# Splitting a batch's first activation tile in two parts, eleven feature tiles and then one

## What was changed

For the first token tile of each batch, `high_a` and `low_a` are called twice: once for feature tiles 0 to 10, placed one step earlier than before, and once for feature tile 11. `project` waits for the second part only ahead of its last feature tile. The split of the weights for the second batch's first step, `high_w(FT)`, moves behind the first batch's last tanh, and in the second batch the parts of the first tile move from behind the last step to beside its last two. The wait `pe.wait_ge(a_done, STEPS)` ahead of `project(TPB)` is unchanged.

```diff
+        A_PARTS = [(t, lo, hi) for t in range(NT)
+                   for lo, hi in (((0, FT - 1), (FT - 1, FT)) if t % TPB == 0 else ((0, FT),))]
+        def a_parts(t, f=FT - 1):
+            return 1 + max(i for i, (t2, lo, hi) in enumerate(A_PARTS) if t2 < t or t2 == t and lo <= f)
-        def tile_steps(t):
+        def tile_steps(t, hi):
             b, c = t // TPB, t % TPB // TPC
-            return 1 + max(s for s in range(STEPS) if SEQ[s][0] // FT == b and SEQ[s][1] == c)
+            return 1 + max(s for s in range(STEPS) if SEQ[s][0] // FT == b and SEQ[s][0] % FT < hi and SEQ[s][1] == c)
...
             def project(t, after=()):
-                pe.wait_ge(a_split, t + 1)
...
                 for f in range(FT):
+                    if (t, f) in [(t2, lo) for t2, lo, _ in A_PARTS]:
+                        pe.wait_ge(a_split, a_parts(t, f))
...
-            def high_a(t):
-                act.wait_ge(a_done, tile_steps(t))
+            def high_a(t, part=0):
+                n = a_parts(t, 0) + part
+                _, lo, hi = A_PARTS[n - 1]
+                act.wait_ge(a_done, tile_steps(t, hi))
...
-                act.activation(ah[t % 2][:, :, :], acts[:, :, tokens(t)], ACT.Copy).then_inc(a_high, 1)
+                act.activation(ah[t % 2][:, lo:hi, :], acts[:, lo:hi, tokens(t)], ACT.Copy).then_inc(a_high, 1)
...
             high_wo(8, 9)
+            high_a(0)
             tanh(s + 5)
-            high_w(FT)
             high_wo(10, 11)
+            high_a(0, 1)
             tanh(s + 6)
             assert s + 6 == SPB - 1
-            for t in range(TPB):
+            high_w(FT)
+            for t in range(1, TPB):
                 high_a(t)
...
-            high_a(TPB)
+                if i == SPB - 3:
+                    high_a(TPB)
+                if i == SPB - 2:
+                    high_a(TPB, 1)
+
             high_a(TPB + 1)
...
             for i in range(1, 7):
+                if i == 5:
+                    low_a(0)
                 gate(s + i)
-                if i == 6:
-                    low_a(0)
                 gated(s + i)
                 if i < 6:
                     low_wo(2 * i - 1)
-                    if i == 5:
-                        low_wo(2 * i + 1)
+                if i == 5:
+                    low_a(0, 1)
+                    low_wo(2 * i + 1)
             low_a(1)
...
             for i in range(SPB):
                 s = SPB + i
+                if i == SPB - 2:
+                    low_a(TPB)
                 gate(s)
                 gated(s)
+                if i == SPB - 2:
+                    low_a(TPB, 1)
...
-            low_a(TPB)
             low_a(TPB + 1)
```

More of the change, by code:

```diff
@@ L1237, in high_expert @@
                 if m == PIECES1:
-                    act.wait_ge(a_split, NT)
+                    act.wait_ge(a_split, len(A_PARTS))
                 act.wait_ge(st_in[m % STAGES], 16 * (m // STAGES + 1))
@@ L1480, in gated, with low_a @@
                 if s == SPB:
-                    dve.wait_ge(a_split, TPB)
+                    dve.wait_ge(a_split, a_parts(TPB - 1))
                 dve.scalar_tensor_tensor(out=acts[:, n % FT, c * CH:(c + 1) * CH], in0=u[:, :], scalar=0.5,
                                          in1=place_of(s, 1), op0=ALU.mult, op1=ALU.mult).then_inc(a_done, 1)
-            def low_a(t):
-                dve.wait_ge(a_high, t + 1)
-                dve.tensor_tensor(al[t % 2][:, :, :], acts[:, :, tokens(t)], ah[t % 2][:, :, :].bitcast(F32),
+            def low_a(t, part=0):
+                n = a_parts(t, 0) + part
+                _, lo, hi = A_PARTS[n - 1]
+                dve.wait_ge(a_high, n)
+                dve.tensor_tensor(al[t % 2][:, lo:hi, :], acts[:, lo:hi, tokens(t)], ah[t % 2][:, lo:hi, :].bitcast(F32),
                                   ALU.subtract).then_inc(a_split, 1)
```

## What the kernel has to compute

```python
def _moe_ref(x, w_gate, w_val, w_out):      # x 1536 x 512, d_ff 1536
    g = x @ w_gate
    silu = g * (1.0 / (1.0 + np.exp(-g)))
    val = x @ w_val
    return (silu * val @ w_out).astype(np.float32)
```

## Baseline

| what | us |
|---|---|
| median of three runs | 612.35 |
| lowest and highest run | 609.36 to 615.41 |
| the profiled execution's own time | 612.99 |
| its span in the trace | 611.2 |
| TensorE busy (its products) | 571.3 |
| VectorE busy | 222.6 |
| ScalarE busy | 213.7 |
| GpSimd busy | 191.5 |

### Its profile

The page is one execution under the profiler, slowest core; times in us unless marked ns, Lnnn a source line. Parts: engine busy times, 40 slices in busy tenths (PEclk is TensorE's granted clock), DMA queues, the critical chain, the costliest instruction groups (busy, mean ns, idle before and its releaser), DMA issues.

```text
span 611.2 us, 10139 instructions
## 1 busy us (share of the span) xinstructions
PE 571.3 (93%) x3722; PEld 504.6 (83%) x3723; DVE 222.6 (36%) x430; ACT 213.7 (35%) x397; POOL 191.5 (31%) x163
## 2 busy tenths in 40 slices
PE   7764999999999899999999989998899999999993
PEld 6543989898999688899999988887788888888882
DVE  3644554455435433113622242317592004600000
ACT  4544544444445211023222233231044433443341
POOL 4013430332267400013133306000155545654542
PEclk9977999999999899999999999999999999999998
DMA  9899955221325120011222014300375113211110
GB/s 211 138 191 218 211 93 117 53 78 45 105 73 168 36 69 35 34 35 36 70 69 67 3 68 156 103 18 35 134 240 161 34 51 138 77 43 51 35 53 19
DMA packets 87363, 54.64 MB, mean 89 GB/s; under 512 B 46552, under 2 KB 77272, under 8 KB 87321
## 3 DMA queue, kind: packets, MB, share of 16 engines
q1 hardware_dynamic: 85000, 46.72, 30.7%
q0 software_dynamic: 2320, 7.34, 3.6%
HBM read 46.56 MB, written 6.55 MB: 87 GB/s over the span
## 4 chain that ended last, share of the span: by engine, by line
PE 86%; DMA 4%; SPq 3%; DVE 2%; issue 2%; ACT 1%; POOL 0%; POOLq 0%; ACTq 0%
PE ps L850 11%; PE ps L852 11%; PE ps L851 11%; PE ps L1057 8%; PE ps L1059 8%; PE ps L1058 8%; PE ps L865 6%; PE ps L867 5%; PE ps L866 5%; PE ps L752 2%; PE ps L801 2%; DMA vw<-vsum 2%; PE ps L1080 2%; PE ps L893 2%; SPq L433 2%
## 5 line engine op out<-in xcount | busy, mean ns | idle before, releaser
L850 PE MATMUL ps<-xTh,wh 128*128 128x384 f32 x384 | 132.8, 346 | 0.0
L852 PE MATMUL ps<-xTh,wl 128*128 128x384 f32 x384 | 128.8, 335 | 0.0
L851 PE MATMUL ps<-xTl,wh 128*128 128x384 f32 x384 | 128.4, 334 | 0.0
L653 POOL TENSOR_TENSOR wl<-wraw,wh 128x1024 fp32r<-128x1024 f32 x24 | 59.3, 2469 | 192.9 <-ACT wh L1197 192.9
L850 PEld LDWEIGHTS ps<-xTh,wh 128*128 128x128 f32 x384 | 72.1, 188 | 2.5 <-issue 1.1
L851 PEld LDWEIGHTS ps<-xTl,wh 128*128 128x128 f32 x384 | 72.2, 188 | 0.0
L852 PEld LDWEIGHTS ps<-xTh,wl 128*128 128x128 f32 x384 | 72.1, 188 | 0.0
L1210 ACT ACTIVATE th<-ps 128x384 f32<-128x384 f32 x48 | 23.6, 492 | 120.2 <-PE ps L852 120.2
L865 PE MATMUL ps<-woh,ah 128*128 128x512 f32 x144 | 58.1, 403 | 5.0 <-DVE al L1487 2.7
L1473 DVE SCALAR_TENSOR_TENSOR u<-th,ps 128x384 f32<-128x384 f32 x48 | 26.6, 553 | 83.6 <-ACT th L1210 83.6
L867 PE MATMUL ps<-woh,al 128*128 128x512 f32 x144 | 56.7, 394 | 0.0
(11 more groups left out here) (193 smaller groups left out, 890.9 us busy)
## 6 DMA issues: line engine op xcount, KB each, us to landing
staged<-in_moe_w SPq DMA_DIRECT2D x24, 512.0 KB, 4.2
wraw<-in_moe_w_gate SPq DMA_DIRECT2D x24, 256.0 KB, 3.1
wraw<-in_moe_w_val SPq DMA_DIRECT2D x24, 256.0 KB, 3.4
vw<-in_v SPq DMA_DIRECT2D x20, 192.0 KB, 5.5
kraw<-in_k SPq DMA_DIRECT2D x12, 256.0 KB, 5.1
qraw<-in_q SPq DMA_DIRECT2D x12, 256.0 KB, 5.2
vraw<-in_v SPq DMA_DIRECT2D x6, 512.0 KB, 6.5
woraw<-in_moe_w_out SPq DMA_DIRECT2D x12, 256.0 KB, 4.4
```

The source lines that it names most:

```text
L653: pool.tensor_tensor(wl[:, r, :, :], wraw[:, r, :, :], wh[:, r, :, :].bitcast(F32), ALU.subtract)\
L850: pe.matmul(o, wh[:, n % 2, part, col], xTh[b][:, t, tok], start=(t == 0), stop=False)
L851: pe.matmul(o, wh[:, n % 2, part, col], xTl[b][:, t, tok], start=False, stop=False)
L852: mm = pe.matmul(o, wl[:, n % 2, part, col], xTh[b][:, t, tok], start=False, stop=(t == KT - 1))
```

## Expected

TensorE was taken to set the time where the change acts. Gains of 2.7 + 1.6 + 1.65 = 5.9 us gave 606.4 us; with half a microsecond allowed for losses, 606.8 us was predicted, range 604.0 to 610.8.

## On the chip

Change in run time: -1.1%.

The changed kernel took 606.51 us (median of six runs, 605.11 to 607.89) and the kernel before, run beside it, 613.22 us (median of six, 609.36 to 616.83). The ratio is 0.9885, 95% interval 0.985 to 0.992: 7.1 us by the ratio (4.9 to 9.2), 6.7 us by the medians. The profiled execution took 605.11 us, its span is 603.3 us.

The account below looks back on a forecast made before the run.

Parts of the forecast that it names:

- Idle time at seam one: Between batch one's last gate step and first output product: TensorE should lose its whole 2.67 us of idle time.
- Slow clock at seam one: First nine output products after seam one: the granted clock of 0.50 costs 1.6 us, rounded up, which should go.
- Seam two: Batch two's first output products should start near 363.6 instead of 365.24, 1.65 us sooner.
- the floor: At seam two, products still wait for the last gated write, which ends at 363.47.
- after seam two, at full clock: Behind seam two, seven products take 1.70 us at full clock, so nine would take about 2.2 us.
- The half microsecond allowed for losses: Half a microsecond allowed for small losses; what follows the seams is bound by TensorE and moves with it.
- The cost on VectorE: About 0.2 us by which the eleven tiles' low part outlasts VectorE's idle time, before a gate nobody waits for.
- The way to the other side: Early low part meets GpSimd's copies, stretches, delays gates at both seams and costs the clock again: 614 us.
- The chances: Whole kernel: 0.42 faster by over 1%, 0.54 within 1%, 0.04 slower by over 1%.

## Afterwards

### Why the prediction was right, and by how much it was short

**The main cause.** The kernel became 6.7 us faster (613.22 to 606.51 us, ratio 0.9885, interval 0.985 to 0.992) because TensorE, which bounds this part, stands idle for less time between a batch's last gate step and its first output product. That place is called a seam; there is one in each batch. The first output products want the first token tile's high and low part, and most of that work was moved in front of the seam, into time when ScalarE and VectorE had nothing to do. The idle time went from 2.67 us to none at the first seam and from 2.36 to 0.65 us at the second, and with the first went the slow clock that followed it. Each seam was treated alone. Dividing and advancing only the first batch's tile, with the weights' split moved, gave 4.1 us (2.0 to 6.3); doing so only for the second batch's tile gave 3.2 us (1.3 to 5.1). Filling both seams with useless products, which keeps the clock full but starts nothing sooner, gave only 1.9 us (0.6 to 3.3). So the larger part of the gain is the idle time itself: 2.83 and 1.71 us in the profiles, 4.5 us together.

**Idle time at seam one, forecast 2.7 us.** It measured 2.83 us, from the distance between the last gate product and the first output product, 3.01 us before and 0.18 after. Right.

**Slow clock at seam one, forecast 1.6 us.** It measured 1.63 us: nine output products took 3.71 us before and 2.08 after. The prediction's own rows gave 1.5 us (3.71 less 2.2) and were rounded up, so the close match is partly luck. The cause was forecast as the idle time ahead of them, and the profiles bear it out. With ten identity products put into the seam, and the projection starting no sooner, the granted clock behind it was 1.00; a second kernel filled in the same way at both seams shows 1.00 there as well, where both profiles with this seam unchanged show 0.50. The times of the filled kernel resolve less: 1.8 us faster, interval 0.0 to 3.6. The Trainium skill, in "TensorE: Matmul & The Clock Gate", section "Part 1: The HAM clock gate", says that recent activity of the array sets its clock, with two levels of 1.2 and 2.4 GHz; by that rule the traces agree, with clock readings of 0.50 and 1.00.

**Seam two, forecast 1.65 us.** The idle time lost was 1.71 us, and the floor stood where it was forecast: the products there still wait for the batch's last gated write, and that wait, 0.65 us, is what is left. The step that was incomplete is "after seam two, at full clock". It took one profile's full clock for a rule and so had no clock term there, and there is one in some executions: four profiles have 2.36 to 2.41 us of idle time at that seam, and in two of them the clock fell to 0.50 behind it, at a cost of 1.6 us each. Half of 1.6 us, as an estimate from those four, is 0.8 us, and the sum becomes 2.83 + 1.63 + 1.71 + 0.8 = 7.0 us, against 6.7 measured by the medians and 7.1 by the ratio. That this share holds over many executions is not shown.

**The half microsecond allowed for losses.** There were none to see at the seams or between them. Together with the missing clock term this can account for 5.5 us forecast and 6.7 measured, but it is not shown to: the interval of the gain, 4.9 to 9.2 us, holds 5.5 as well. The forecast of 606.8 us lies nearer to the measured 606.51 than the gain does to the measured gain, and that is luck: the forecast started from 612.35, and the kernel before took 613.22 us over six runs.

**The cost on VectorE, forecast 0.2 us before a gate that nobody waits for.** The gate follows the previous gated write at 2.65 us instead of 2.60, and TensorE shows no wait. Right, and smaller.

**The way to the other side.** It was that the early low part would meet GpSimd and stretch. The place in which it was put avoids that: eleven feature tiles took 1.61 us. But the effect is real. With GpSimd's split of the gate weights put back in its old place, the last twelfth of the low part took 2.47 us instead of 0.28, and the seam still stayed closed, because its products come 7.5 us later. Moving that split alone, with nothing divided, took the two weight copies from 4.14 to 1.28 us, cut seam one's idle time to 1.67 us, left the clock behind it full, and gave 2.4 us (0.9 to 4.0). So part of what was lost at seam one could be had without dividing anything; once the tile is divided, the move adds nothing that the trace shows.

**The chances.** 0.54 was put on a change within 1%, on a sum of 5.9 us that is 0.96% of the time; the measured 1.15% is above, but its interval, 0.8 to 1.5%, lies on both sides of that bound. With a clock term of 0.8 us the sum would have been above it.

**What stays open.** Dividing the tile was never separated from starting it earlier. A tile left whole, with both parts made as soon as the step that writes its last feature tile is done, was not run. By the profile after, that write ends at 196.92 at seam one; with 1.49 us for the whole tile's high part and 1.74 us for its low part, as in the kernel before, the low part would end near 200.2, and the first output product starts at 200.33. At seam two the same sum (from 354.16, with 1.48 and 1.75 us) ends near 357.4, about 1.2 us behind the start of the last gate. With 0.56 and 0.55 us for the gate and the gated write the floor would then move by some 0.2 us. As an estimate from these rows, most of the gain might be had without the division; what is shown is that starting the work earlier closes the seam, not that two parts are needed.

The profiles also differ where the change does nothing. The last gate product of batch one starts between 200.15 and 202.06 us, and from seam two to the end they take 244.9 to 250.5 us. The longest is 4.5 us above the kernel before, 1.6 us behind seam two, 1.5 us around the stretch from 418 to 438 us, and 1.4 us at the end; in each of the three its clock is lower. The shortest, the profile after, owes 0.9 us of its difference to TensorE's last idle time, some 13 us before the end, which is 0.70 to 2.14 us long in the eight profiles. The 1.7 us that the profile after has less ahead of seam one and behind seam two is not put down to the change. Nor do the timed runs fix the clock's share: their mean granted clock is 0.9775 over six runs of the changed kernel and 0.975 over 31 of the kernel before, which over 607 us is about 1.5 us, as an estimate, but the six runs alone spread from 0.974 to 0.98.

### What to carry to other kernels

Where the bounding engine waits at a seam between two stages, look at which part of the operand is the last to be ready, and prepare everything else one step earlier; the remaining piece may even be slow, as long as its consumer comes late in the next stage. Try the earlier place without the division too, since the two are separate changes. Count the clock with the idle time, and do not take one profile's full clock behind a gap of 2.4 us as the rule: look at several, and at the clock in the stages behind as well. And before dividing an operation that is late, look at what stretched the operation in front of it: here a split of weights for a stage 50 us away.

### What the hardware showed that was not expected

The same idle time of TensorE has two outcomes. At the two seams, over the profiles of the eight kernels, the clock fell behind 2.71 and 2.67 us of idle time, and behind two of four gaps of 2.36 to 2.41 us; it did not fall behind 1.67, 0.65, 0.45, 0.44 or 0.35 us. In one of the falls the first three products ran at full clock before it came. Elsewhere the length of one gap tells even less. Near the end the clock fell behind 1.96 us in one kernel and stayed full behind 2.14 us in another. Between 418 and 438 us, where routing products alternate with waits, it fell in all eight profiles, although no idle time of TensorE from 414 us to the last of these falls is longer than 1.06 us; its mean over the 20 us is 0.74 to 0.91.

A small VectorE operation with two inputs in SBUF can last until a GpSimd operation beside it ends: 128 columns took 2.47 us, from 198.51 to 200.98, beside a GpSimd operation that ran from 198.00 to 200.84. The Trainium skill, in "SBUF — State Buffer", section "SBUF: two separate sides", says that the two engines share a pair of ports under an exclusive lock held for the whole instruction. The trace agrees: the small operation ended 0.14 us behind GpSimd's, and took 0.28 us where GpSimd was idle.
